# A batch loop of four engines written out, in a scan-attention and feed-forward kernel

**Trace summary.** One profiled execution on the slowest core, in us unless ns is written; L12 is line 12 of the kernel. 1 busy time (PEld: TensorE's weight loads), 2 busy tenths in 40 slices (PEclk: granted clock), 3 DMA queues, 4 the chain that ended last, 5 costly groups with the idle time before them and its releaser, 6 DMA issues.

```text
span 1404.2 us, 31127 instructions
## 1 busy us (share of the span) xinstructions
PE 1284.9 (92%) x12416; PEld 824.3 (59%) x12416; DVE 782.6 (56%) x1189; ACT 497.0 (35%) x1088; POOL 529.7 (38%) x722
## 2 busy tenths in 40 slices
PE   0477689999999999999999999999999999999998
PEld 0376546656565656666565656666565666665555
DVE  7877666564757546564757546564757555341101
ACT  2433434334343434334343344334343342321100
POOL 4505082633545453633555452633544452000000
PEclk9996789999999999999999999999999999999999
DMA  9600101010010101010010101010010100000000
GB/s 197 233 15 14 44 2 35 11 35 27 2 43 2 49 14 35 11 35 27 2 43 2 50 14 35 11 35 27 2 43 2 48 13 2 10 1 17 1 0 17
DMA packets 43248, 42.27 MB, mean 30 GB/s; under 512 B 27600, under 2 KB 32976, under 8 KB 43088
## 3 DMA queue, kind: packets, MB, share of 16 engines
q1 hardware_dynamic: 39632, 35.40, 9.2%
q10 hardware_dynamic: 3456, 4.72, 0.9%
HBM read 35.39 MB, written 4.72 MB: 29 GB/s over the span
## 4 chain that ended last, share of the span: by engine, by line
PE 79%; DVE 8%; POOL 5%; issue 4%; ACT 2%; DMA 1%; SPq 0%; DVEq 0%; ACTq 0%; POOLq 0%
PE mo L450 27%; PE mo L464 16%; PE mo L457 14%; PE mo L471 7%; PE tr L512 3%; PE sc L545 3%; POOL chain_tmp L331 2%; PE sc L576 2%; PE mo L479 2%; PE sc L551 1%; DMA un<-in_a_im_dram 1%; PE tr L596 1%; POOL un L332 1%; PE sc L538 1%; PE tr L605 1%
## 5 line engine op out<-in xcount | busy, mean ns | idle before, releaser
L464 PE MATMUL mo<-x2T,w_sb 128*128 128x384 f32 x864 | 298.4, 494 | 4.7 <-ACT x2T L651 4.7
L464 PEld LDWEIGHTS mo<-x2T,w_sb 128*128 128x128 f32 x864 | 157.9, 190 | 107.3 <-ACT x2T L651 7.1
L450 PE MATMUL mo<-xT,wg_sb 128*128 128x384 f32 x576 | 207.9, 498 | 0.0
L450 PE MATMUL mo<-xT,wv_sb 128*128 128x384 f32 x576 | 205.8, 494 | 0.0
L457 PE MATMUL mo<-h,wo_sb 128*128 128x384 f32 x576 | 198.5, 490 | 0.0
L886 DVE TENSOR_TENSOR QT<-QT,MB 96x768 f32<-96x768 f32 x96 | 100.2, 1044 | 86.1 <-PE sc L545 52.8
L450 PEld LDWEIGHTS mo<-xT,wg_sb 128*128 128x128 f32 x576 | 107.2, 193 | 66.1 <-issue 2.4
L457 PEld LDWEIGHTS mo<-h,wo_sb 128*128 128x128 f32 x576 | 105.0, 190 | 63.5 <-issue 1.4
L450 PEld LDWEIGHTS mo<-xT,wv_sb 128*128 128x128 f32 x576 | 104.4, 190 | 61.2
L755 ACT COPY MK<-KT 96x768 f32<-96x768 f32 x80 | 74.0, 926 | 180.9 <-DVE KT L876 180.7
L876 DVE TENSOR_TENSOR KT<-KT,MB 96x768 f32<-96x768 f32 x96 | 118.2, 1231 | 1.6 <-DVE h L857 1.5
(11 more groups left out here) (138 smaller groups left out, 1805.8 us busy)
## 6 DMA issues: line engine op xcount, KB each, us to landing
kn<-in_k_dram SPq DMA_DIRECT2D x16, 288.0 KB, 4.4
qn<-in_q_dram SPq DMA_DIRECT2D x16, 288.0 KB, 4.4
out_dram<-x2T ACTq DMA_DIRECT2D x24, 192.0 KB, 1.9
un<-in_a_re_dram SPq DMA_DIRECT2D x15, 288.0 KB, 3.1
un<-in_a_im_dram SPq DMA_DIRECT2D x15, 288.0 KB, 3.3
w_sb<-in_moe_w_dram SPq DMA_DIRECT2D x3, 1152.0 KB, 15.1
vc<-in_v_dram SPq DMA_DIRECT2D x32, 72.0 KB, 2.3
vraw<-in_v_dram SPq DMA_DIRECT2D x32, 72.0 KB, 2.3
```

Source lines behind the costliest of these rows:

```text
L450: last = nc.tensor.matmul(mo[bank][:, 0:TOK], w[:, c, g * P:(g + 1) * P], xT[:, c, :], start=c == 0, stop=c == KM - 1)
L464: last = nc.tensor.matmul(mo[bank][:, 0:TOK], w3_sb[i][:, c, g * P:(g + 1) * P], x2T[:, c, :], start=c == 0, stop=c == KM - 1)
```

**Starting point.**

| what | value |
|---|---|
| time, median of 3 runs | 1407.9 us (1406.4 to 1408.64) |
| the profiled execution | 1405.97 us, span 1404.2 us |
| instructions | 31127 |
| PE busy | 1284.9 us (92%) |
| DVE busy | 782.6 us (56%) |
| ACT busy | 497.0 us (35%) |
| POOL busy | 529.7 us (38%) |
| instruction queues (q8, q14) | 1.67 MB and 0.48 MB |

**Reference program.**

```python
def _attn_ref(q, k, v, a_re, a_im):
    B, H, S, D = q.shape                       # 4, 8, 768, 48
    mag = np.sqrt(a_re * a_re + a_im * a_im)
    scale = np.minimum(mag, 0.999) / (mag + 1e-06)
    a_re_n, a_im_n = (a_re * scale, a_im * scale)
    for t in range(S):
        ar, ai = (a_re_n[:, :, t, :, None], a_im_n[:, :, t, :, None])
        new_re = ar * S_re - ai * S_im
        new_im = ar * S_im + ai * S_re
        kv = np.einsum('bhd,bhe->bhde', k[:, :, t], v[:, :, t])
        S_re, S_im = (new_re + kv, new_im)
        y[:, :, t] = np.einsum('bhd,bhde->bhe', q[:, :, t], S_re)
    return y

x = attn_out.transpose(0, 2, 1, 3).reshape(B * S, H * D)     # 3072 x 384
g = x @ w_gate                                               # 384 x 1536
x = (g * (1 / (1 + np.exp(-g))) * (x @ w_val)) @ w_out       # 1536 x 384
h = np.maximum(np.maximum(x @ w1, x @ w2), x @ w3)           # 384 x 768
return h @ w_out2                                            # 768 x 384
```

**Modification.** The four `Fori` loops become Python loops, so the program holds twelve slots in place of four on each of the four engines, and `b` is an integer. The tests that told a register from an integer by `isinstance` are adapted: two of them compare with `B - 1` or 0 directly, which gives what it gave for the registers. No engine computes anything else, and the order on each is the same.

```diff
         def has(b, p, a):
             norm = isinstance(a, str) and a not in ("M", "B", "X", "U")
-            return not (isinstance(b, int) and norm and p + (a in AHEAD) + 1 >= SLOTS)
+            return not (b == B - 1 and norm and p + (a in AHEAD) + 1 >= SLOTS)
         def is_early(b, p):
-            return isinstance(b, int) and b == 0 and p < EARLY
+            return b == 0 and p < EARLY
...
         def ended(b, p, i):
-            return isinstance(b, int) and b == B - 1 and (p, i) > (SLOTS - 1, TR_PRE)
+            return b == B - 1 and (p, i) > (SLOTS - 1, TR_PRE)
...
             pe.wait_ge(ld_w, 16 * (2 * 4 * HQ + 5))
-            with pe.Fori(0, B - 1) as b:
+            for b in range(B - 1):
                 for p in range(EARLY, EARLY + SLOTS):
                     slot(b, p, MOE_FILLS[p % QUADS])
             for p in range(EARLY, SLOTS):
...
-            with act.Fori(0, B - 1) as b:
+            for b in range(B - 1):
...
-            with dve.Fori(0, B - 1) as b:
+            for b in range(B - 1):
...
-            with pool.Fori(0, B - 1) as b:
+            for b in range(B - 1):
                 for p in range(EARLY, EARLY + SLOTS):
                     slot(b, p)
             slot(B - 1, EARLY)
```

More of the change, by code:

```diff
@@ L285, in last_y @@
         def last_y(eng, b, p):
-            if isinstance(b, int) and b == 0 and p == 0:
+            if b == 0 and p == 0:
                 return
@@ L385, in load_a @@
             def load_a(b, p):
-                rotated = max(p - 1, 0) if isinstance(b, int) and b == 0 and p <= EARLY else per_slot(b, p, 1, 0)
+                rotated = max(p - 1, 0) if b == 0 and p <= EARLY else per_slot(b, p, 1, 0)
                 for plane, src in enumerate((a_re, a_im)):
```

**Predicted.** TensorE sets the pace in the twelve looped slots, so only its waits can be won. Pass ends 5.4 us (3.7 waits, 1.7 exit) plus 1 to 2 us from constants make 7 us: 1401 us, range 1396 to 1405 us.

**Effect.** About level: a run takes 0.27% less time than it did.

| | kernel before | loops written out |
|---|---|---|
| time, median of 22 runs | 1408.95 us (1404.1 to 1413.31) | 1404.54 us (1402.58 to 1406.44) |
| ratio, 95% interval | | 0.9973 (0.9965 to 0.9982) |
| span of the profiled execution | 1404.2 us | 1403.0 us |
| instructions | 31127 | 29507 |
| instruction queues (q8, q14) | 1.67 and 0.48 MB | 1.61 and 0.28 MB |

The kernel is faster by 0.27%, about 4 us. The two profiled executions differ by only 1.2 us, because they did not have the same start: over the first 300 us the granted clock was 0.87 after and 0.90 before, and TensorE reaches the product at the end of the first looped tile pair at 486.75 us and not at 484.44 us. So the two traces are compared stage by stage.

What follows compares the result with a forecast made beforehand.

Steps and rivals of the forecast that it cites:

- First step: Ends of looped passes one and two: TensorE's waits of 1.86 and 1.88 us for ScalarE nearly vanish, 3.7 us.
- Second step: End of pass three: the extra 1.7 us of 36 matmuls is TensorE's own exit from the loop and goes too.
- Third step: VectorE's chains before the last products, and ScalarE's drains: constants replacing register arithmetic save 1 to 2 us over six tiles.

**Why the prediction was wrong in size and right in direction.**

**The main cause of the measured gain.** ScalarE's sequencer stood for 2.5 us after each of the loop's two jumps back, at the start of a slot, where TensorE needs ScalarE's first copy. TensorE stood 1.9 us for it both times, 3.7 us in sum, and with the small delays just behind it fell back by 2.3 us each time, 4.6 us in all. With ScalarE's loop alone written out the kernel took 0.9977 of the time before (0.9968 to 0.9987), against 0.9973 for all four loops; with the three others written out and ScalarE looped, 1.0005 (0.9995 to 1.0015). With all loops kept and ScalarE's jump moved to a place in the slot where it waits 4.29 us for VectorE anyway, the ratio was 0.9974.

**First step, the two waits at the ends of the passes: right, and priced a little low.** The prediction read 1.86 and 1.88 us of TensorE's wait out of the trace and put them down to ScalarE's end of pass. Both vanished, and they are all of the gain: 3.7 us of waits, or 4.6 us by what TensorE fell back, against 4.4 us between the medians and 3.8 us by the ratio (2.5 to 4.9 us by its interval).

**Second step, 1.7 us for TensorE's exit from the loop: wrong.** The prediction saw 36 matmuls take 13.57 us before the exit of the third pass and 11.88 us before the end of the second, and called the difference the exit's price. It was the granted clock. Busy time by stretch, with the clock last but two, kernel before:

```profile
798.00:802.00 4.00, 2.62 (x8) 1.63 (x9) 2.90 (x5) 0.00 (x0) 3.61 (x6) 1.00 0.12 24
1113.00:1117.00 4.00, 2.73 (x7) 1.60 (x8) 2.79 (x5) 0.00 (x0) 3.53 (x6) 0.84 0.10 19
```

Kernel with the loops written out:

```profile
798.00:802.00 4.00, 2.62 (x6) 1.56 (x7) 2.82 (x5) 0.00 (x0) 3.55 (x6) 0.79 0.14 24
1113.00:1117.00 4.00, 2.14 (x7) 1.38 (x8) 3.30 (x6) 0.00 (x0) 3.57 (x6) 1.00 0.22 40
```

For part of such a stretch TensorE ran at 1.2 and not at 2.4 GHz, right after the 1.9 us in which it had waited for VectorE. Without any loop the same thing happened one batch earlier, at 799 us, and took 13.54 us for the same 36 matmuls. It has nothing to do with the loop's exit. In the kernel before, TensorE's compare at the exit came at 1121.98 us, when the slow stretch was over, and its record is 0.08 us long. With TensorE's loop kept and ScalarE's cut into six passes, the same 36 matmuls before the same exit took 11.88 us; with TensorE written out and ScalarE alone looped they took 13.54 us. So the change could not remove it: in this pair of traces it only moved. The row was beside a loop's end, and that was taken for the reason, though the clock of that stretch could have been asked for.

**Third step, 1 to 2 us from constants in place of registers: nothing.** They do shorten VectorE's chain: from its first sum of squares to its last product of the normalisation it took at least 9.26 us in the looped slots, and 9.10 us with constants. But TensorE's wait for VectorE over the looped stretch went from 9.3 to 10.4 us, and two kernels that keep the registers, with ScalarE alone written out (on the three other engines) and with ScalarE's jump moved (on all four), gained as much as the full change. Of the 1.1 us more, nearly all is one wait, 2.23 in place of 1.07 us, behind an input transfer that came 0.5 us later. So when this chain begins matters more than 0.16 us of its length. Whether those 0.16 us would reach TensorE if it began at the same time, no run shows.

**The sum.** Of the 7 us that were forecast, the 3.7 us of the two waits were real and the other 3.3 us, 1.7 for the exit and about 1.6 for the registers, were not; 1401 us was forecast and 1404.54 us came, 4.4 us below the median before of the same runs.

**Why the jump was dear.** It is the length of the pass that is jumped back over. Over 493 instructions ScalarE's next record came 2.5 us after the branch; with six passes of 248 instructions it came after 0.25 us, and the kernel had the whole gain (0.9977) with five jumps. With these passes filled up to 496 instructions by waits long satisfied, all five jumps stalled for 2.5 to 2.8 us again and the kernel took 1.0067 of the time before (1.005 to 1.0084); the same padding without a loop on ScalarE cost nothing (0.9976). That is 12.7 us between the medians, 2.5 us for each jump, of which the traces show 2.2 to 2.5 us at each.

The Trainium skill, Runtime: NRT & Kernel Launch, section Instruction fetch mechanics, says that an engine streams its instructions in blocks of 256, holds two of them, fetches only straight ahead, and stalls when a taken branch leads outside of them. The traces fit this: 248 instructions back was free, and after 384 (GpSimd), 493 and 496 (ScalarE) and 572 (VectorE) the gap was there. Where between 248 and 384 the edge lies, and whether it goes by the number of instructions or by how a pass lies across such blocks, no run here shows. The page gives TensorE a larger store of 2048 instructions; its pass of 3205 is longer, and its branch record took 3.3 us, which fits. The same section gives the stall as a reason for unrolling; here halving the length of the pass did as well.

**What to carry to other kernels.**

Price a hardware loop's jump by the length of the pass and by the place of the jump, on each engine by itself: in this kernel only the engine whose first work in the new pass was waited for paid, and a shorter pass, or a loop cut where that engine idles anyway, gave the whole gain without writing the loop out. Before a longer duration of the same matmuls is put down to the code around them, look at the granted clock of that stretch. And do not add up register arithmetic in waits unless the wait that it lies in is shown to shrink.

**What the runs showed of the hardware.**

- After a taken branch over a pass of 384 instructions or more, the next record of the sequencer came, in the kernel before, 2.5 to 2.6 us later on ScalarE and GpSimd, 2.8 to 3.0 us on VectorE and 3.3 to 3.4 us on TensorE; after one over 248 instructions on ScalarE, 0.25 to 0.28 us.
- TensorE lost nothing by its own stall of 3.3 us: queued matmuls kept it busy until the sequencer was back, and written out together with VectorE and GpSimd it gained nothing (1.0005).
- Between 320 and 1130 us, where TensorE was busy for 97% of the time (789.2 of 810 us) and nearly always at 2.4 GHz, a single wait of 1.9 us was followed by some microseconds at 1.2 GHz, which cost 1.7 us over 36 matmuls. At other places, and in other kernels' traces at the same place, waits as long were followed by none: before the product at 799 us the kernel before waited 1.96 us and its 36 matmuls took 11.88 us.
- 31 waits already satisfied, put in front of a copy that ScalarE waited at least 2.6 us for, did not lengthen the kernel.
